# First batch's attention in plain fp32 matmuls, sums of x on VectorE, weights prepared pair by pair

## The edit

In the first batch, q is copied out of PSUM once in fp32 (half by ScalarE, half by VectorE), kv once in fp32, and the output and the mean of squares are plain fp32 matmuls in place of three and two fp32r ones; x_new of that batch is copied by VectorE. The order of the loads at the start changes, part of them is issued from ScalarE's queue, and eight matmuls on the identity stand ahead of the first attention. The sums of x are four operations of VectorE, in another order of sums, for every batch; GpSimd had them for all but the first. Of the first MLP's nine weight blocks GpSimd sums all, two ahead of the batches and the others one per product step, and it rounds the first two only; ScalarE rounds the rest and VectorE splits them one per step. In the second MLP, VectorE sums the input weights and ScalarE and VectorE split the output weights pair by pair within the first iteration of each half; GpSimd did both. Not shown below: the new buffers qT (PairBuffers) and kv_full and one more constant; the two buffers of g_hi and g_lo changed places; ScalarE's order of rounding; small shifts in the chunks of the first MLP (three waits of TensorE moved from ahead of the first chunk to its fourth products, h splits reordered); S steps' wait counts.

```diff
+    POOL_W = 2
+    WARM = 8
 
 
...
                     sp.dma_start(blocks(w_sum[n])[:, h, :, :], w_v[n % 3][:, h, n // 3, :, :]).then_inc(w_in[n], 16)
 
-            load_pair(0, 0)
-            load_pair(0, 1)
-            load_w(0)
+            for dst, src in pair_loads(0, 0)[0:4]:
+                sp.dma_start(dst, src).then_inc(qkv_in[0], 16)
+            load_pair(0, 2)
             for half in range(2):
                 sp.dma_start(columns[half * D:(half + 1) * D, 0:1],
                              g_norm.rearrange("(d o) -> d o", o=1)).then_inc(g_in, 16)
-            load_pair(0, 2)
             load_pair(0, 3)
+            load_w(0)
             load_w(1)
+            load_pair(1, 0)
             load_w(2)
-            load_pair(1, 0)
             load_w(3)
             load_pair(1, 1)
...
             def prepare_w(n):
 
                 pool.wait_ge(w_in[n], 32)
+                if n == POOL_W:
+                    pool.wait_ge(x_ready, 5)
+                elif n > POOL_W:
+                    pool.wait_ge(h11_ready, n - 2)
                 sum_w(w_sum[n], pool.wait_ge, w_summed, 4 * n)
-                pool.wait_ge(w_summed, 4 * (n + 1))
-                nc.gpsimd.tensor_copy(w_hi[n][:, :, :, :], w_sum[n][:, :, :, :]).then_inc(w_hi_ready, 1)
-
+                if n < POOL_W:
+                    pool.wait_ge(w_summed, 4 * (n + 1))
+                    nc.gpsimd.tensor_copy(w_hi[n][:, :, :, :], w_sum[n][:, :, :, :]).then_inc(w_hi_ready, 1)
...
             pool.wait_ge(ident_ready, 1)
-            for n in range(5):
+            for n in range(Q):
                 prepare_w(n)
-
+            sum_h_3(0)
+            sum_h_1(0)
+            for p in range(NE):
+                pool.wait_ge(e_in[p], 32)
+                sum_w(e_sum[p], pool.wait_ge, e_summed, 4 * p)
...
-
-            def sum_win(half, i):
-
-                pool.wait_ge(win_in[i], 32 * (half + 1))
-                sum_w(win_sum[i], pool.wait_ge, win_summed, 4 * (NP * half + i))
-
-            for half in range(HALVES):
-                for i in range(NP):
-                    sum_win(half, i)
-                for i in range(NP):
-                    n = NP * half + i
-                    raw, hi, lo = (w[:, 2 * i:2 * i + 2, :] for w in (wo2_raw, wo2_hi, wo2_lo))
-                    pool.wait_ge(wo2_in[i], 32 * (half + 1))
-                    nc.gpsimd.tensor_copy(hi, raw).then_inc(wo2_hi_ready, 1)
-                    pool.wait_ge(wo2_hi_ready, n + 1)
-                    nc.gpsimd.tensor_tensor(lo, raw, hi.bitcast(F32), ALU.subtract).then_inc(wo2_ready, 1)
 
...
...
+                        pe.wait_ge(qT_hi_ready, PAIRS)
+                        pe.wait_ge(qT_copied, PAIRS)
+                    elif not full:
+                        pe.wait_ge(qT_ready, n - PAIRS)
                     km, vm, kt, vt, qi = (t[j % 2] for t in (k_main, v_main, k_tail, v_tail, q_in))
                     squares = [(h, t_ps[h * D:(h + 1) * D, 0, HALF + h * D:HALF + (h + 1) * D]) for h in range(2)]
                     for r in range(KR):
@@ -655,15 +624,30 @@
                         o = t_ps[:, r // RH, (r % RH) * QP:(r % RH + 1) * QP]
                         mm = nc.tensor.transpose(o, qi[:, r, :, :], ident[0:QP, 0:QP])
                     mm.then_inc(qT_done, 1)
+                elif step[0] == "O" and full:
+                    pe.wait_ge(kv_copied, 2 * (n + 1))
+                    pe.wait_ge(qT_hi_ready, n + 1)
+                    pe.wait_ge(qT_copied, n + 1)
+                    if refill:
+                        pe.wait_ge(ms_used, n - sets + 1)
+                    for o, tile in zip(banks, two(use.qT[:, :])):
+                        mm = nc.tensor.matmul(o, kv_full[:, j % 2, :], tile, start=True, stop=True)
+                    mm.then_inc(o_done, 1)
+                elif step[0] == "S" and full:
+                    pe.wait_ge(o_copied, n + 1)
+                    pe.wait_ge(sq_full, n + 1)
+                    for o, tile in zip(banks, two(use.sq[:, :])):
+                        mm = nc.tensor.matmul(o, head_mean[:, :].bitcast(F32), tile, start=True, stop=True)
+                    mm.then_inc(ss_done, 1)
                 elif step[0] == "O":
-                    pe.wait_ge(qT_ready, n + 1)
+                    pe.wait_ge(qT_ready, n - PAIRS + 1)
                     if refill:
                         pe.wait_ge(ms_used, n - sets + 1)
...
@@ -786,19 +776,16 @@
 
             pe.wait_ge(ident_ready, 1)
             pe.wait_ge(consts_ready, CONSTS)
-            for step in "T0 T1 O0 O1 T2 S0 T3 S1 O2 O3 S2 S3".split():
+            for n in range(WARM):
+                nc.tensor.matmul(pair[1][:, 0, 0:P], ident[:, :], ident[:, :], start=True, stop=True)
+            for step in "T0 O0 T1 S0 O1 T2 S1 O2 T3 S2 O3 S3".split():
                 attention(step, 0, (steady, second)[int(step[1]) % 2], 2)
-            attention("T0", 1)
-            pe.wait_ge(qT_ready, PAIRS)
+            x_product_1(0, 0, 0, 0)
             pe.wait_ge(ms_used, PAIRS)
-            x_product_1(0, 0, 0, 0)
             batches(pe, batch)
             pe.wait_ge(ms_used, PAIRS * B)
             h_product_1(0, 0)
             x_products_4_3(B - 1, Q - 1, 1)
-            pe.wait_ge(h12_ready, Q * B)
-            pe.wait_ge(h21_maxed, 2 * GROUPS * B)
...
                 n = PAIRS * a + j
+                full = at_start(a)
                 refill = not (isinstance(n, int) and n < sets)
                 t_ps, u = use.t_ps, use.u_ps[:, :, 0:HALF]
                 qT_hi, sq, sq_hi, rinv, nt = use.qT_hi, use.sq, use.sq_hi, use.rinv, use.nt
-                if step[0] == "T":
+                if step[0] == "T" and full:
+                    act.wait_ge(qT_done, n + 1)
+                    if refill:
+                        act.wait_ge(o_done, n - sets + 1)
+                    src = t_ps[:, 0, HALF:HALF + P]
+                    for half in range(2):
+                        s = slice(half * D, (half + 1) * D)
+                        nc.scalar.activation(kv_full[s, j % 2, s], src[s, s], ACT.Copy).then_inc(kv_copied, 1)
+                    nc.scalar.activation(use.qT[:, 0:HALF], t_ps[:, 0, 0:HALF], ACT.Copy).then_inc(qT_hi_ready, 1)
+                elif step[0] == "O" and full:
+                    act.wait_ge(o_done, n + 1)
+                    if refill:
+                        act.wait_ge(ss_done, n - sets + 1)
+                    nc.scalar.activation(halves(sq[:, :]), u, ACT.Square).then_inc(sq_full, 1)
+                elif step[0] == "T":
...
@@ -1024,16 +1026,25 @@
                 s = slice(0, 4) if part == 0 else slice(4, 7)
                 nc.scalar.activation(e_hi[p][:, s, :, :], e_sum[p][:, s, :, :], ACT.Copy).then_inc(e_hi_ready, 1)
 
+            def round_w(n):
+
+                act.wait_ge(w_summed, 4 * (n + 1))
+                nc.scalar.activation(w_hi[n][:, :, :, :], w_sum[n][:, :, :, :], ACT.Copy).then_inc(w_rounded, 1)
+
+            for dst, src in pair_loads(0, 0)[4:6]:
+                act.dma_start(dst, src).then_inc(qkv_in[0], 16)
+            for dst, src in pair_loads(0, 1):
+                act.dma_start(dst, src).then_inc(qkv_in[1], 16)
             nc.scalar.preload_act_table_set("natural_log_exp_and_others")
             act.wait_ge(consts_ready, CONSTS)
-            for step in "T0 T1 O0 C0 O1 C1 T2 S0 T3 S1 O2 C2 O3 C3 S2 S3".split():
-                attention(step, 0, (steady, second)[int(step[1]) % 2], 2)
-            round_x(0, 0)
-            attention("T0", 1)
-            for s in range(1, 7):
+            for step in "T0 O0 T1 S0 O1 T2 S1 O2 T3 S2 O3 X0 S3 X1".split():
+                if step[0] == "X":
+                    round_x(0, int(step[1]))
+                else:
+                    attention(step, 0, (steady, second)[int(step[1]) % 2], 2)
+            copy_ts1(0, 0, 0)
+            for s in range(2, 5):
                 round_x(0, s)
-            act.wait_ge(x_new_ready, PAIRS)
-            copy_ts1(0, 0, 0)
 
             def batch(b, m, par):
...
                             round_x(b + 1, 4)
+                        if at_start(b) and n + POOL_W < Q:
+                            round_w(n + POOL_W)
                     else:
...
+                fresh = isinstance(it, int) and it in (0, NCH)
                 copy_u2(it, 0)
                 rectify(it, (1, 1, 0))
+                if fresh and it == 0:
+                    round_win(0, NP - 1)
                 copy_s1(it, 1)
                 round_g(it, (1, 1, 0))
                 copy_u3(it, 0)
...
                 t_ps, qT_hi, qT_lo = use.t_ps, use.qT_hi, use.qT_lo
                 sq, sq_hi, sq_lo, rinv, nt = use.sq, use.sq_hi, use.sq_lo, use.rinv, use.nt
-                if step[0] == "T":
-                    dve.wait_ge(kv_hi_ready, 2 * (n + 1))
+                full = at_start(a)
+                if step[0] == "T" and full:
+                    dve.wait_ge(qT_done, n + 1)
+                    if n >= sets:
```

(155 more changed lines are left out.)

137 lines of the change are left out of this document (58 added, 79 removed).

## What the kernel has to compute

```python
# q, k, v: (8, 8, 576, 64), g_norm: (64,), all fp32
def _attn_ref(q, k, v, g_norm):
    kv = np.einsum('bhsd,bhse->bhde', k, v)
    out = np.einsum('bhsd,bhde->bhse', q, kv)
    rms = np.sqrt(np.mean(out * out, axis=-1, keepdims=True) + 1e-06)
    return (out / rms * g_norm).astype(np.float32)

# x: (4608, 512), w1, w2, w3: (512, 768), w_out: (768, 512)
def _moe_ref(x, w1, w2, w3, w_out):
    h = np.maximum(np.maximum(x @ w1, x @ w2), x @ w3)
    return (h @ w_out).astype(np.float32)

# x: (4608, 512), w_in: (512, 2048), w_out: (2048, 512), s, b: (1,)
def _moe2_ref(x, w_in, w_out, s, b):
    h = x @ w_in
    r = np.maximum(h, 0.0)
    g = s * (r * r) + b
    return (g @ w_out).astype(np.float32)
```

## The kernel as it stood

| what | value |
|---|---|
| median of 3 runs | 1494.4 us (1494.17 to 1494.89) |
| the profiled execution | 1494.49 us, span 1492.4 us |
| mean granted TensorE clock | 0.981 |
| TensorE matmul busy | 1418.2 us (95%) |
| TensorE weight load busy | 1315.3 us (88%) |
| VectorE busy | 966.1 us (65%) |
| ScalarE busy | 718.2 us (48%) |
| GpSimd busy | 233.9 us (16%) |
| chain that ended last, share by engine | PE 85%, DVE 8%, issue 2%, ACT 2%, POOL 2% |
| TensorE busy in 0 to 10 us, in 10 to 58 us | 2.68 us, 24.59 us |
| TensorE busy in 58 to 130 us | 64.47 us, granted clock 0.88 |
| TensorE busy in 720 to 890 us | 164.54 us, granted clock 0.97 |

### Profiler output for the unedited kernel

One profiled execution on the slowest core, in us unless ns is written; L12 is line 12 of the kernel. 1 busy time (PEld: TensorE's weight loads), 2 busy tenths in 40 slices (PEclk: granted clock), 3 DMA queues, 4 the chain that ended last, 5 costly groups with the idle time before them and its releaser, 6 DMA issues.

```text
span 1492.4 us, 23966 instructions
## 1 busy us (share of the span) xinstructions
PE 1418.2 (95%) x8676; PEld 1315.3 (88%) x8676; DVE 966.1 (65%) x1471; ACT 718.2 (48%) x1299; POOL 233.9 (16%) x175
## 2 busy tenths in 40 slices
PE   5589999999999999999799999999998999999999
PEld 5579999899999999999689898898987989898897
DVE  5976666666666668988865373654778465484752
ACT  4445554555555535555445363553655345262450
POOL 5910101010100141332700000000171000000000
PEclk9689999999999999999899999999999999999999
DMA  8222223133132044444301111010340312213111
GB/s 243 67 73 73 84 68 105 52 94 104 59 86 81 33 138 150 165 189 155 143 29 57 44 55 70 28 56 36 107 149 20 120 50 77 77 49 126 49 36 64
DMA packets 124826, 129.16 MB, mean 87 GB/s; under 512 B 52032, under 2 KB 88896, under 8 KB 124736
## 3 DMA queue, kind: packets, MB, share of 16 engines
q1 hardware_dynamic: 124736, 127.95, 26.3%
HBM read 85.46 MB, written 42.47 MB: 86 GB/s over the span
## 4 chain that ended last, share of the span: by engine, by line
PE 85%; DVE 8%; issue 2%; ACT 2%; POOL 2%; SPq 0%; DMA 0%; DVEq 0%; ACTq 0%
PE pair L628 30%; PE pair L811 22%; PE pair L891 9%; PE pair L890 9%; PE pair L889 9%; PE pair L620 2%; PE pair L656 1%; PE pair L651 1%; PE pair L669 1%; DVE block_sb L1734 1%; DVE first_nt L1347 1%; DVE h_lo L1454 1%; DVE first_qT_lo L1332 1%; ACT first_qT_hi L944 1%; POOL win_sum L521 1%
## 5 line engine op out<-in xcount | busy, mean ns | idle before, releaser
L628 PE MATMUL pair<-x_hi,w_hi 128*128 128x288 f32 x1008 | 307.7, 305 | 35.9 <-DVE c L1396 16.3
L628 PE MATMUL pair<-x_lo,w_hi 128*128 128x288 f32 x1008 | 301.0, 299 | 0.0
L628 PE MATMUL pair<-x_hi,w_lo 128*128 128x288 f32 x1008 | 300.0, 298 | 0.0
L811 PE MATMUL pair<-y_hi,win_hi 128*128 128x384 f32 x672 | 228.0, 339 | 13.8 <-ACT s_sb L1212 9.6
L628 PEld LDWEIGHTS pair<-x_hi,w_hi 128*128 128x128 f32 x1008 | 192.5, 191 | 43.7 <-DVE c L1396 21.6
L891 PE MATMUL pair<-wo_hi,g_lo 128*128 128x512 f32 x576 | 228.7, 397 | 0.0
L890 PE MATMUL pair<-wo_lo,g_hi 128*128 128x512 f32 x576 | 227.5, 395 | 0.0
L811 PE MATMUL pair<-y_hi,win_lo 128*128 128x384 f32 x672 | 227.4, 338 | 0.0
L811 PE MATMUL pair<-y_lo,win_hi 128*128 128x384 f32 x672 | 227.3, 338 | 0.0
L889 PE MATMUL pair<-wo_hi,g_hi 128*128 128x512 f32 x576 | 226.5, 393 | 0.0
L628 PEld LDWEIGHTS pair<-x_lo,w_hi 128*128 128x128 f32 x1008 | 193.2, 192 | 0.0
(11 more groups left out here) (150 smaller groups left out, 2224.2 us busy)
## 6 DMA issues: line engine op xcount, KB each, us to landing
y_raw<-y_scratch SPq DMA_DIRECT2D x12, 1536.0 KB, 6.8
h_scratch<-h_sb SPq DMA_DIRECT2D x24, 576.0 KB, 3.3
h_raw<-h_scratch SPq DMA_DIRECT2D x6, 2304.0 KB, 9.1
q_in<-in_q_dram SPq DMA_DIRECT2D x64, 144.0 KB, 2.6
y_scratch<-y_sb SPq DMA_DIRECT2D x12, 768.0 KB, 3.8
part_scratch<-out_sb SPq DMA_DIRECT2D x36, 256.0 KB, 2.0
out_sb<-part_scratch SPq DMA_DIRECT2D x36, 256.0 KB, 2.6
out_dram<-out_sb SPq DMA_DIRECT2D x36, 256.0 KB, 2.0
```

Source lines behind the costliest of these rows:

```text
L628: mm = nc.tensor.matmul(bank, w[:, kt, :], m[:, kt, :], start=start and kt == 0 and n == 0, stop=kt == kts - 1 and n == 2, skip_group_chec ...
L811: mm = nc.tensor.matmul(bank, wt[i][:, w, kt, :], mt[:, m, kt, :], start=start and kt == 0 and n == 0, stop=stop and kt == KH - 1 and n == ...
```

## Forecast, written ahead of the run

The prediction took TensorE's products to bound the kernel end to end, so only its idle stretches could shrink. 10 + 2 + 9 + 2 - 1.4 = 21.6 us took 1494.4 to about 1473 us, range 1461 to 1485.

## Timing with the edit

New time over old: 0.9842, so faster.

The changed kernel takes 1469.85 us (median of 4 runs, 1467.44 to 1475.17) against 1494.64 us before: a ratio of 0.9842, 95% interval 0.9824 to 0.9859, or 24.8 us less. The profiled execution took 1467.44 us, its span is 1465.6 us.

The account below looks back on a forecast made before the run.

Parts of the forecast that it names:

- The start: Before the first batch's products of x: some 8 us from earlier rounding and splitting, 2 to 3 from shorter attention; 10 us.
- The rest of the first batch: Waits inside the first batch: GpSimd's part shrinks, but VectorE and ScalarE take over weight splits; only 2 us gained.
- The strongest way to the other side: VectorE falls behind at batch boundaries and in the first batch, late weights hold TensorE; 1500 us, chance of slower 0.06.
- The later batches: Four sums of x per later batch fill VectorE's slack; charged 0.2 us in each of seven batches, 1.4 us lost.
- The second MLP: At its start, the chain through GpSimd's weight sums goes, with less slack on VectorE and ScalarE: 9 us of 13.8 gained.
- 2 for the clock: Less idling before the stretches of lowered granted clock, 720 to 890 us and 58 to 130 us, gives 2 us.

## Afterwards

### Why the prediction was right in its sum and wrong in its steps

The forecast was 1473 us (1461 to 1485), faster with 0.91; measured were 1469.85 us, 24.8 us less against a forecast sum of 21.6. That the sum came out is luck: one step missed by 17.4 us to one side and another by 12.9 us to the other.

**The main cause.** Most of the gain comes from this: the second MLP's weights are summed and split on VectorE and ScalarE and no longer on GpSimd: with that part alone put back the kernel took 1488.4 us, 18.5 us more than the changed one. In the traces before and after it is 6.6 us in the second MLP's first iteration, where TensorE waited for a copy behind a rounding that waited for GpSimd's sums, and 8.1 us at the change from the first to the second half of the hidden width, where GpSimd's splits slowed VectorE (4.02 us for two operations that take 1.15 us after). The second cause is the place of two scalings in VectorE's order: with them alone put back it took 1476.9 us, 7.1 us more.

**The start, forecast 10 us: size right, not kept.** The forecast had x's first quarter ready ahead of the last pair's norm and three operations, about 3.5 us, behind the last x_new. That holds: the third product, which it spoke of, starts 3.2 us behind the last x_new and 13.1 us earlier than before. The second product of the first batch starts 7.3 us earlier, the next product step 11.7 us. But the reading of it was partly wrong: the matmul at 58.45 us was taken for the first product of x, and that one had run at 44.0 us already; 58.45 is the third product, the first to need a sum of x. About half of the gain comes from something the sum did not name: GpSimd is idle while VectorE works on x. With all of GpSimd's weight work done early the next product step began 5.5 us later (4.4 to 7.4 us against the six kernels that have GpSimd idle there). How the rest divides between the plain fp32 attention (the last x_new comes 4.3 us earlier) and the order of x's sums was not run apart.

**The rest of the first batch, forecast 2 us gained: it lost 15.4 us.** So the second batch starts 3.7 us later than before, and nothing of the start's gain reached it. This is the step that failed: "VectorE and ScalarE take over weight splits in that batch, so I count only 2 us". It weighed amounts of work. What mattered was the order: VectorE stood 14.8 us in six waits for ScalarE's rounding of a weight block, with the sum that TensorE needed behind it. With the same splits moved behind those sums the kernel took 1461.4 us, 8.4 us less than the changed one; with the rounding on GpSimd 1462.6 us. The stretch from the first batch's product step 1 to the second batch took 67.0 us before, 82.4 after, 73.1 and 72.8 with these two; so 9.3 of the 15.4 us were the order, and some 6 us are left in either. The strongest way to the other side was near to it (VectorE falls behind, with "the late weights holding TensorE 3 us in each batch and 8 us in the first"), with too small a size for the first batch, and none of it came in the later ones.

**The later batches, charged 1.4 us: they gained 11.5 us.** The forecast priced the four sums that VectorE takes over and found room for them; that was right: with the sums back on GpSimd the kernel took 1470.5 us, 0.7 us from the changed one. It did not price the other lines in that stage: the scaling of x_new for pairs 0 and 2 moved one product step later, off the place right ahead of the sum that TensorE waited for (9.9 us in 13 waits in these batches). With the scalings alone put back these batches took 440.6 us, against 431.6 in the changed kernel and 443.0 before: 9.0 of the 11.5 us, or 7 to 9 with the spread between kernels. The 16.3 us of waits for c were in the forecast's own rows, and their releaser's neighbour in VectorE's order would have told it.

**The second MLP, forecast 9 us plus 2 for the clock: 14.7 us in the traces, 18.5 us when undone alone.** The forecast was that the chain through GpSimd's sums of the weights goes, and that VectorE and ScalarE have little slack to take them. Right in place, and in mechanism for the first iteration; at the change of halves, 8.1 us, it was VectorE slowed beside GpSimd's splits of the output weights, which the forecast did not name. The term was set too low: VectorE and ScalarE had the slack that it doubted. In the changed kernel the second iteration starts 62.8 us after the first, and undisturbed iterations take 62.6 us. The clock is in this figure: before, the granted clock fell to half, 1.2 GHz of 2.4, for 10.2 us at 720.2 us and for 6.8 us at 1123.0 us, in and behind TensorE's stops of 8.06 and 3.94 us; after, for 6.8 us at 708.4 us, at a stop of 2.80 us, and not at all at the change of halves. With the weights back on GpSimd it fell in both places again. The Trainium skill, "TensorE: Matmul & The Clock Gate", section "What's actually happening", states that the gate has these two levels and that idling brings the lower one; these traces agree.

**What stays open.** With the rounding on GpSimd the first batch still takes 5.8 us more than before from its product step 1 on. With GpSimd working earlier 1.2 us of this are left, but the start then loses 5.5 us; no arrangement tried had both. All three kernels that shortened the first batch took some 3 us longer in the chunks of the first MLP's second product (139.1 to 139.5 us against 136.0), for a cause not found. The 2.8 us that the undisturbed iterations of the second MLP gained, some 0.3 us each, were not traced to a cause either; they stayed when the weights went back to GpSimd (62.6 us each), so these are not it.

### What to carry to other kernels

In a kernel with one instruction stream for each engine, ask of every operation that is moved what it will wait for at its new place and what stands behind it there: 2 us of work that waits 5 us ahead of a 0.45 us operation cost TensorE 4 us, and the same work a few lines further on cost little. A wait in the profile names its releaser; read the rows just ahead of the releaser on its own engine, since a cheap move there (here two operations of 0.8 us) can be worth more than a change of engine. And price each stage of a many-part change apart: here one stage lost 15 us that had been expected to gain 2, and another gained 11 that had been expected to lose 1.

### What the runs showed of the hardware

VectorE slows beside GpSimd, and not in all its operations. From the trace of the kernel with the rounding on GpSimd, both engines' rows in order of time:

```profile
64.94 0.73 POOL L523 TENSOR_TENSOR w_sum<-w_sum 128x256 f32<-128x256 f32 x1
65.04 2.53 DVE L1397 TENSOR_TENSOR w_lo<-w_sum,w_hi 128x1792 fp32r<-128x1792 f32 x1
65.76 2.39 POOL L525 TENSOR_TENSOR w_sum<-w_sum 128x256 f32<-128x256 f32 x1
67.49 0.45 DVE L1429 TENSOR_TENSOR c<-pair,tu 128x288 f32<-128x288 f32 x1
...
69.33 1.68 POOL L539 CAST w_hi<-w_sum 128x1792 fp32r<-128x1792 f32 x1
69.52 1.80 DVE L1464 TENSOR_TENSOR h_sb<-h_sb,c 128x288 f32<-128x288 f32 x1
...
75.28 2.09 POOL L539 CAST w_hi<-w_sum 128x1792 fp32r<-128x1792 f32 x1
75.76 3.50 DVE L1397 TENSOR_TENSOR w_lo<-w_sum,w_hi 128x1792 fp32r<-128x1792 f32 x1
...
79.91 0.44 DVE L1458 TENSOR_TENSOR h_sb<-h_sb,c 128x288 f32<-128x288 f32 x1
...
86.64 2.02 DVE L1397 TENSOR_TENSOR w_lo<-w_sum,w_hi 128x1792 fp32r<-128x1792 f32 x1
```

The sum c, with one input in PSUM, takes 0.45 us while GpSimd works. A maximum with both inputs in SBUF takes 1.80 us beside GpSimd's cast, and 0.44 us at 79.91 us with little beside it; the split, also two SBUF inputs, takes 3.50 us and 2.02 us without. The Trainium skill, "GPSIMD Engine Reference", section "1. Specifications", says that the two engines share SBUF interfaces, with contention for VectorE's instructions with two SBUF inputs; these rows agree. GpSimd's operations slow as well: the one that begins just before VectorE's split takes 0.73 us, and the one that begins inside it 2.39 us.

The start of product step 1 in the first batch varies by itself: in the six kernels that are alike up to this point it lay at 53.5 to 56.5 us in one profile of each, so differences of up to 3 us there mean nothing.
